# Capped attention and feed-forward on one core: attention regrouped by pairs of heads, with half-height score matmuls

### Which function is being tuned?

```
q, k, v: (4, 12, 448, 64) float32      w_in: (768, 2048)   w_out: (2048, 768)
scores = q @ k.T / 8 ;  scores = cap * tanh(scores / cap)
attn = exp(scores - max) / sum         x = (attn @ v), heads side by side: (1792, 768)
h = x @ w_in ;  g = where(h > 0, h, exp(min(h, 0)) - 1) ;  out = g @ w_out
```

### What was edited?

The unit of attention becomes one key tile of a pair of heads. The q of both heads is transposed together into 128 rows, and so is k; each is split once. A score tile takes, for each head, three matmuls of 64 rows (high by high, high by low, low by high); head 0 uses rows 0 to 63 and head 1 rows 64 to 127, they write to different PSUM banks, and they alternate in the program. The rounding of probabilities moves from VectorE to ScalarE; the low parts of probabilities, v and weights, and the normalising of batch 0, move from GpSimd to VectorE. In batch 0 three probability buffers are used, and the values follow the scores by two units. The attention units are spread over the first 26 of the 28 chunks. The diff, cut:

```diff
+ITEMS = [("h", t) for t in range(KF)] + [("y", c, h) for c in range(CO) for h in range(2)]
+LAST_PV = 25
+def steps(r):
+    if r == 0:
+        return [([u], None) for u in range(UNITS)]
+    at = [[] for _ in ITEMS]
+    if r < B:
+        for u in range(UNITS):
+            at[u * 26 // UNITS].append(u)
+    return list(zip(at, ITEMS))
...
         def _(pe):
+            def turn_qk(n, y_turns):
+                wait(pe, y_rows_ready, y_turns)
+                pe.wait_ge(q_loaded, 32 * (n + 1))
+                wait(pe, q_lo_ready, n)
                 for c in range(NT):
+                    last = nc.tensor.transpose(t_ps[0][:, c * T:(c + 1) * T],
+                                               q_nat[:, c, :, :].rearrange("p h d -> p (h d)"), ident[0:T, 0:T])
+                last.then_inc(q_turned, 1)
...
-            def scores(b, s, u):
...
-                for j in range(2):
-                    c = 2 * u + j
-                    keys = k_stack[i][:, c * T:(c + 1) * T]
-                    nc.tensor.matmul(s_ps[0:T, j, 0:S], keys, q_his[i][:, :], start=True, stop=False)
-                    last = nc.tensor.matmul(s_ps[0:T, j, 0:S], keys, q_los[i][:, :], start=False, stop=True)
+            def scores(m):
+                n, c = m // NT, m % NT
+                i = n % 2
+                if c == 0:
+                    pe.wait_ge(q_lo_ready, n + 1)
+                    pe.wait_ge(k_lo_ready, n + 1)
+                wait(pe, tanh_ready, m)
+                keys = slice(c * T, (c + 1) * T)
+                for t, (kk, qq) in enumerate(((k_hi, q_hi), (k_hi, q_lo), (k_lo, q_hi))):
+                    for h in range(2):
+                        rows = slice(h * D, (h + 1) * D)
+                        last = nc.tensor.matmul(s_ps[0:T, h, 0:S], kk[i][rows, keys], qq[i][rows, :],
+                                                start=t == 0, stop=t == 2)
                 last.then_inc(scores_ready, 1)
...
+            for r in range(1, B + 1):
+                for k, (units, item) in enumerate(steps(r)):
+                    for u in units:
+                        scores(r * UNITS + u)
+                        if u % NT == 1 and qk_turns < TOTAL:
+                            turn_qk(qk_turns, y_turns)
+                            qk_turns += 1
+                    if item[0] == "h":
+                        hidden(r - 1, item[1])
+                    else:
+                        output(r - 1, item[1], item[2])
...
+                    for u in units:
+                        if u:
+                            prob_v(r * UNITS + u - 1)
...
         def _(act):
+            def split_qk(n):
...
+                nc.scalar.copy(q_hi[i][:, :], t_ps[0][:, 0:S]).then_inc(q_hi_ready, 1)
+                act.wait_ge(k_turned, n + 1)
+                nc.scalar.copy(k_hi[i][:, :], t_ps[1][:, 0:S]).then_inc(k_hi_ready, 1)
...
+                if m >= UNITS:
+                    act.wait_ge(prob_ready, m + 1)
+                    act.wait_ge(pv_done, m - 1)
+                    nc.scalar.copy(prob_hi[m % 2][:, :, :], prob[m % 2][:, :, :]).then_inc(prob_hi_ready, 1)
...
         def _(dve):
+            def low_qk(n):
+                i = n % 2
+                dve.wait_ge(q_hi_ready, n + 1)
+                nc.vector.tensor_sub(q_lo[i][:, :], t_ps[0][:, 0:S], q_hi[i][:, :].bitcast(F32)).then_inc(q_lo_ready, 1)
+                dve.wait_ge(k_hi_ready, n + 1)
+                nc.vector.tensor_sub(k_lo[i][:, :], t_ps[1][:, 0:S], k_hi[i][:, :].bitcast(F32)).then_inc(k_lo_ready, 1)
+            def low_prob(m):
+                dve.wait_ge(prob_hi_ready, m - UNITS + 1)
+                nc.vector.tensor_sub(prob_lo[m % 2][:, :, :], prob[m % 2][:, :, :],
+                                     prob_hi[m % 2][:, :, :].bitcast(F32)).then_inc(prob_lo_ready, 1)
+            def low_weights(w):
+                dve.wait_ge(w_hi_ready, w + 1)
+                nc.vector.tensor_sub(w_half(w, 1), w_raw_view(w), w_half(w, 0).bitcast(F32)).then_inc(w_lo_ready, 1)
...
         def _(pool):
-            def split_v(b, s):
...
-            def low_prob(b, s, u):
...
-            def low_weights(w):
...
-            def finish(j):
```

More of the change, by code:

```diff
@@ L47 @@
 PAIRS = H // 2
+TOTAL = B * PAIRS
+UNITS = NT * PAIRS
 HALF = KF // 2
@@ L52, with chunk_after @@
 LEAD = 3
[L57 to L64, removed]
-WARM_FIRST, WARM_SPLIT = 16, 26
-def chunk_of(item):
[L74 to L83, removed]
+VC = D + 2
+WARM_FIRST, WARM_SPLIT = 16, 26
+ITEMS = [("h", t) for t in range(KF)] + [("y", c, h) for c in range(CO) for h in range(2)]
[8 more added lines that the diff above has]
+    return list(zip(at, ITEMS))
+def chunk_of(item):
+    return item[1] if item[0] == "h" else KF + 2 * item[1] + item[2]
+def chunk_after(m, w, lead):
     if w + lead < CHUNKS:
@@ L112, in attention_feed_forward @@
         ident = sb("ident", [P, P])
[L114 to L120, removed]
+        q_nat = sb("q_nat", [T, NT, 2, D])
+        k_nat = sb("k_nat", [T, NT, 2, D])
+        v_nat = sb("v_nat", [T, 2, NT, D])
+        q_hi = [sb(f"q_hi{i}", [P, S], F32R) for i in range(2)]
+        q_lo = [sb(f"q_lo{i}", [P, S], F32R) for i in range(2)]
+        k_hi = [sb(f"k_hi{i}", [P, S], F32R) for i in range(2)]
+        k_lo = [sb(f"k_lo{i}", [P, S], F32R) for i in range(2)]
+        v_hi = [sb(f"v_hi{i}", [T, 2, NT, P], F32R) for i in range(2)]
+        v_lo = [sb(f"v_lo{i}", [T, 2, NT, VC], F32R) for i in range(2)]
         prob = [sb(f"prob{u}", [T, 2, S]) for u in range(2)]
@@ L136, in attention_feed_forward @@
         y_cols = [sb(f"y_cols{i}", [P, S]) for i in range(2)]
-        y_rows = sb("y_rows", [T, NT, DM])
-        qk_ps = pb("qk_ps", [P, 512])
+        y_rows = sb("y_rows", [T, NT * DM])
+        y_view = y_rows[:, :].rearrange("p (c m) -> p c m", m=DM)
+        v_size = 2 * NT * P
+        v_whole = [y_rows[:, i * v_size:(i + 1) * v_size].rearrange("p (h c e) -> p h c e", h=2, c=NT)
+                   for i in range(2)]
+        prob_first = [prob[0][:, :, :], prob[1][:, :, :],
+                      y_rows[:, 2 * v_size:2 * v_size + 2 * S].rearrange("p (h s) -> p h s", h=2)]
         s_ps = pb("s_ps", [P, 2, 512])
@@ L142, in attention_feed_forward @@
         acc_ps = [pb(f"acc_ps{i}", [P, 512]) for i in range(2)]
-        yt_ps = pb("yt_ps", [P, 512])
+        t_ps = [pb(f"t_ps{i}", [P, 512]) for i in range(2)]
         cap_loaded = sem("cap_loaded")
@@ L148, in attention_feed_forward @@
         ones_ready = sem("ones_ready")
-        v_sides_ready = sem("v_sides_ready")
         ident_zero = sem("ident_zero")
         ident_ready = sem("ident_ready")
[L152 to L156, removed]
+        q_loaded = sem("q_loaded")
+        k_loaded = sem("k_loaded")
+        v_loaded = sem("v_loaded")
+        v_whole_loaded = [sem(f"v_whole_loaded{i}") for i in range(2)]
+        q_turned = sem("q_turned")
+        k_turned = sem("k_turned")
+        q_hi_ready = sem("q_hi_ready")
+        k_hi_ready = sem("k_hi_ready")
+        q_lo_ready = sem("q_lo_ready")
+        k_lo_ready = sem("k_lo_ready")
         scores_ready = sem("scores_ready")
@@ L188, in wait @@
         def wait(eng, s, value):
-            if not isinstance(value, int) or value > 0:
+            if value > 0:
                 eng.wait_ge(s, value)
         block = ctx.enter_context(nc.Block())
[L195 to L206, removed]
         def w_cols(w):
@@ L218, in w_half, with probs, load_qk, load_v_whole @@
             return w_pair[w % RING][:, half, 0:w_cols(w)]
+        def probs(m):
+            return prob_first[m % 3] if m < UNITS else prob[m % 2][:, :, :]
         @block.sync
         def _(sp):
[L223 to L238, removed]
+            def load_qk(n):
+                b, j = n // PAIRS, n % PAIRS
+                wait(sp, q_turned, n)
+                for h in range(2):
+                    sp.dma_start(q_nat[:, :, h, :], q_rows[b, 2 * j + h]).then_inc(q_loaded, 16)
+                wait(sp, k_turned, n)
+                for h in range(2):
+                    sp.dma_start(k_nat[:, :, h, :], k_rows[b, 2 * j + h]).then_inc(k_loaded, 16)
+            def load_v_whole(n):
+                wait(sp, pv_done, 4 * (n - 1))
+                for h in range(2):
+                    sp.dma_start(v_whole[n % 2][:, h, :, 0:D], v_rows[0, 2 * n + h]).then_inc(v_whole_loaded[n % 2], 16)
+            def load_v(n):
+                wait(sp, v_ready, n - PAIRS)
+                sp.dma_start(v_nat[:, :, :, :].rearrange("p h c d -> p h (c d)"),
+                             v_t[n // PAIRS, n % PAIRS]).then_inc(v_loaded, 16)
             def load_raw(w):
@@ L278, in weights @@
+                chunk = chunk_after(m, w, RING - 1)
                 if chunk and chunk[0] > 0:
                     fetch_split(*chunk)
[L281 to L307, removed]
@@ L309, in _, with inputs @@
-            batches(one_batch)
+            def inputs(n, c):
+                if c == 0 and PAIRS < n + 1 < TOTAL:
```

(225 more changed lines are left out.)

370 lines of the change are left out of this document (64 added, 306 removed).

### What did one profiled run look like?

How to read it: one execution, slowest core, us unless ns; L and a number is a source line. 1 busy time by engine, 2 the same in 40 slices (tenths; PEclk the granted TensorE clock), 3 DMA queues, 4 the chain that set the end, 5 groups by cost and what they waited for, 6 DMA issues and landing times.

```text
span 770.4 us, 9432 instructions
## 1 busy us (share of the span) xinstructions
PE 728.9 (95%) x3546; PEld 642.4 (83%) x3546; DVE 518.2 (67%) x716; ACT 355.6 (46%) x478; POOL 267.8 (35%) x163
## 2 busy tenths in 40 slices
PE   7969897988899998999999998999999999999997
PEld 6545587877799988999999997999999998999996
DVE  4759887888876687888855475879875466554000
ACT  5959565555565535445645433554644541110000
POOL 2212165555775743333433341423343351000000
PEclk8989899999999999999999998999999999999999
DMA  5252447657476577556545436655655426667542
GB/s 121 54 159 60 95 163 237 205 186 229 145 265 221 204 252 215 164 171 221 190 144 182 156 106 180 198 182 187 205 166 164 158 94 201 229 216 272 206 179 71
DMA packets 118236, 135.88 MB, mean 176 GB/s; under 512 B 69328, under 2 KB 94352, under 8 KB 112048
## 3 DMA queue, kind: packets, MB, share of 16 engines
q1 hardware_dynamic: 117232, 131.16, 52.8%
q0 software_dynamic: 960, 4.13, 2.0%
HBM read 104.60 MB, written 30.67 MB: 176 GB/s over the span
## 4 chain that ended last, share of the span: by engine, by line
PE 81%; DVE 10%; DMA 5%; SPq 2%; issue 1%; ACT 1%; POOL 1%; DVEq 0%
PE acc_ps L378 19%; PE acc_ps L379 19%; PE acc_ps L380 19%; PE s_ps L337 4%; PE s_ps L338 4%; DMA qk_nat<-in_k 4%; PE o_ps L351 3%; PE o_ps L366 3%; PE o_ps L367 3%; PE o_ps L368 3%; DVE g_hi L666 3%; PE qk_ps L326 2%; PE yt_ps L416 1%; DVE q_los L588 1%; SPq L229 1%
## 5 line engine op out<-in xcount | busy, mean ns | idle before, releaser
L767 POOL TENSOR_TENSOR prob_lo<-prob,prob_hi 112x896 fp32r<-112x896 f32 x72 | 158.7, 2205 | 132.9 <-DVE prob_hi L603 132.9
L378 PE MATMUL acc_ps<-x_hi,w_pair 128*128 128x448 f32 x384 | 145.1, 378 | 14.9 <-DVE g_lo L668 12.2
L379 PE MATMUL acc_ps<-x_lo,w_pair 128*128 128x448 f32 x384 | 143.7, 374 | 0.0
L380 PE MATMUL acc_ps<-x_hi,w_pair 128*128 128x448 f32 x384 | 143.2, 373 | 0.0
L378 PE MATMUL acc_ps<-g_hi,w_pair 128*128 128x448 f32 x384 | 141.6, 369 | 0.0
L379 PE MATMUL acc_ps<-g_lo,w_pair 128*128 128x448 f32 x384 | 141.1, 368 | 0.0
L380 PE MATMUL acc_ps<-g_hi,w_pair 128*128 128x448 f32 x384 | 141.0, 367 | 0.0
L492 ACT ACTIVATE prob<-s_ps,tanh_scale 112x896 f32<-112x896 f32 x84 | 84.7, 1009 | 69.1 <-PE s_ps L338 67.9
L521 ACT ACTIVATE e_sb<-acc_ps 128x448 f32<-128x448 f32 x64 | 34.8, 544 | 150.6 <-PE acc_ps L380 150.4
L378 PEld LDWEIGHTS acc_ps<-x_hi,w_pair 128*128 128x128 f32 x384 | 74.6, 194 | 23.9 <-POOL w_pair L773 10.1
L495 ACT ACTIVATE prob<-prob,cap_sb 112x896 f32<-112x896 f32 x84 | 87.8, 1045 | 2.7
(11 more groups left out here) (56 smaller groups left out, 1058.5 us busy)
## 6 DMA issues: line engine op xcount, KB each, us to landing
w_pair<-w_split SPq DMA_DIRECT2D x48, 768.0 KB, 4.8
w_pair<-w_split SPq DMA_DIRECT2D x36, 1024.0 KB, 5.0
w_split<-w_pair SPq DMA_DIRECT2D x16, 768.0 KB, 5.4
w_split<-w_pair SPq DMA_DIRECT2D x12, 1024.0 KB, 6.5
w_raw<-in_moe_w_in SPq DMA_DIRECT2D x16, 384.0 KB, 3.8
w_raw<-in_moe_w_out SPq DMA_DIRECT2D x12, 512.0 KB, 4.4
qk_nat<-in_q SPq DMA_DIRECT2D x48, 112.0 KB, 4.8
qk_nat<-in_k SPq DMA_DIRECT2D x48, 112.0 KB, 4.8
```

The lines of the kernel that those rows point to most:

```text
L378: nc.tensor.matmul(acc[:, 0:S], wh, rows_hi(a), start=first and a == 0, stop=False)
L379: nc.tensor.matmul(acc[:, 0:S], wh, rows_lo(a), start=False, stop=False)
L380: last = nc.tensor.matmul(acc[:, 0:S], wl, rows_hi(a), start=False, stop=final and a == blocks - 1)
L767: nc.gpsimd.tensor_tensor(prob_lo[u][:, :, :], prob[u][:, :, :], prob_hi[u][:, :, :].bitcast(F32), ALU.subtract).then_inc(prob_lo_ready, 1)
```

### How fast was the old version?

| what | value |
|---|---|
| time, median of 3 runs | 771.23 us (769.63 to 771.39) |
| the profiled execution | 772.25 us, span 770.4 us |
| TensorE matmul busy | 728.9 us, 95% |
| VectorE busy | 518.2 us, 67% |
| ScalarE busy | 355.6 us, 46% |
| GpSimd busy | 267.8 us, 35% |
| mean granted TensorE clock | 0.973 |
| chain that ended last | TensorE 81%, VectorE 10%, DMA 5% |

### What happened to the run time?

New time over old: 1.0105, so slower.

The changed kernel takes 778.65 us (776.3 to 782.35) against 771.31 us before: ratio 1.0105, with an interval of 1.0071 to 1.0140. It is slower by about 1%, where 3% faster was forecast.

A forecast was written before the change was run, and what follows sets the result against it. The prediction took TensorE to set the time almost everywhere, with VectorE holding it up in batch 1's stage. Its terms: 771.2 - 11 (stall) - 8 (batch 0) - 7 (scores) = 745 us, range 729 to 775 us.

The forecast's parts named there:

- VectorE's stall in batch 1's stage goes: Batch 1's stage: emptying GpSimd removes most, not all, of TensorE's stall on VectorE (12.2 us of g_lo waits); -11 us.
- the two engines slow each other: Batch 1's stage: GpSimd and VectorE hinder each other where GpSimd works hardest; a VectorE rounding averages 0.94 us.
- an undisturbed rounding: VectorE in batch 1's stage: a rounding should cost about 0.6 us but averages 0.94 us.
- Batch 0 gets shorter: Batch 0's attention: wider splits, fewer steps between engines, and copies and rounds off the path; -8 us.
- wider splits and fewer steps: Batch 0: part of the reason given for its -8 us, the steps being those between engines.
- The scores gain 2.4 us a stage: Interleaved stages: 144 half-height matmuls, side by side, replace 96 full-height; half the gain kept, -7 us for three.
- the strongest counter-case: Scores: half-height matmuls run one after another, 9.7 us more per stage, batch 0 gains little; 786 us in all.
- paid for changing between full and half height: Scores: allowance for height changes on TensorE, taking half the side-by-side gain and leaving 2.4 us a stage.
- the height term: Scores on TensorE: the cost of changing between full and half height, allowed for as half the side-by-side gain.

### Why was the prediction wrong?

The forecast was 745 us, with 729 to 775 us as the range; the measured 778.65 us is outside it and in the other direction. The main cause of the slower outcome is the sharing of PSUM banks, the buffers that matmuls and transposes write and other engines read: the change makes TensorE wait, at two places above all, until another engine has emptied banks that it needs next. With both waits taken away, by queuing some splits earlier and by using idle banks in batch 0, the same changed kernel takes 747.69 us, 0.9683 of the kernel before. The step that failed is the path of the forecast: it set both waits at nothing, and without them the kernel takes 31.0 us less. The change of array height is the second cause, 11.7 us by the run without it, where a gain of 7 us was forecast. That the kernel without the two waits comes near 745 us is luck: the scores lost, and batches 0 and 1 gained more than forecast, some 10 and 21 us where 8 and 11 were named.

- **VectorE's stall in batch 1's stage goes, -11 us: right, and too small.** With GpSimd empty the rounding of the hidden values fell from 939 to 394 ns on average, the waits for the hidden values' low parts (12.2 us) went, all of them and not most, and the stage took 190.0 us in place of 205.1, although 6.3 us of the new bank waits lie in it. Of the gain, 4.3 us are waits for loads of q and k that went too; the forecast had not named them. The reason given, that the two engines slow each other, was borne out: with the probabilities' low parts alone back on GpSimd, the low weights on VectorE went from 947 to 1750 ns. The rounding stayed at 394 ns there; that GpSimd had slowed it in the kernel before is read from that kernel's timeline, where one rounding lasted 5.66 us beside three GpSimd instructions, and no run put these back beside it. The 0.6 us that the forecast took for an undisturbed rounding was too much: it takes 0.39 us.
- **Batch 0 gets shorter, -8 us: wrong, the stage grew by 6.0 us.** The step counted operations and not banks. Before, the heads took turns in two output banks; now a pair takes both at once, so the next pair's first value matmul waits until VectorE has made four copies: five stops of 1.9 us, 9.6 us in all, with a lower granted clock behind four of the five (a mean of 0.73 from 40 to 45 us). With the even pairs in two idle accumulator banks the stage went from 92.3 to 76.1 us and the whole kernel fell by 13.8 us. A shortening was there behind this wait, 10.1 us against the kernel before, but not only for the reason given, wider splits and fewer steps: before, TensorE waited 6.3 us in this stage for a load of q and k, and such a stop is gone. How the 10.1 us divide was not measured.
- **The scores gain 2.4 us a stage, -7 us: wrong in sign.** The two heads do run side by side, 0.20 us for a pair, so the strongest counter-case named ahead, that they would run one after another, did not happen. The size that failed is what was to be "paid for changing between full and half height", set at half of the gain: it is 0.39 us a block (the six score matmuls between full-height work), 24 blocks a stage, 9.4 us, and the three slots against four give back only 4.9 us. With four full-height matmuls in place of the six (the third product left out) the kernel took 11.7 us less; with six full-height ones, in a single run, 14.7 us more, and in both the longer starts around a block were gone. The Trainium skill, page "TensorEngine Tiling (Array Packing)", section "Tiling Modes", says that a change of tiling mode drains TensorE; the trace agrees that a change costs time, 0.10 us on each of two starts on the way in and two on the way out, and does not show whether TensorE runs empty.
- **No term: the output's transposes wait for q and k.** The old kernel had a bank for each; the changed one shares two banks, so the output's transposes wait until ScalarE and VectorE have split the q and k just transposed into them, and these splits were queued behind a unit's tanh, exp, rounding and low part and, after these, a reciprocal and at times low weights and a split of x: 12.8 us of waits over the interleaved stages, each as long as this second part. With the splits queued ahead of that part the waits vanished and the kernel fell by 17.4 us to 761.21 us. That is more than the waits themselves; the granted clock of 0.69 for 4 us after one of them can explain a part of the excess, and how much was not measured. The shift of low parts to VectorE had fed this wait: with the probabilities' low parts back on GpSimd, in a single run, it fell to 7.3 us and the kernel to 773.45 us. A third wait on the shared banks, 4.4 us in two stops of q's transposes, was in no run taken away.

The size of the height term is not closed to the last microsecond: by the timeline a block of four full-height matmuls would save 0.19 us, 13.8 us over the 72 interleaved blocks, and the run gave 11.7 us.

### What carries over to other kernels?

When a change regroups work, redraw the table of who holds which PSUM bank until which copy, and walk it in queue order: in this kernel two such waits were worth 31 us, more than the 24 us by which the change beats the kernel before without them. Such a wait was cured here by queuing the engine's reading of the bank earlier, and by banks that are idle in that stage, without touching the arithmetic. By the figures of this case, running two half-height matmuls side by side pays only if a block between two changes of height is long: here a change there and back cost 0.39 us, about two matmuls of 448 columns, and the block saved one.

### What did the runs show of the hardware that was not expected?

- A pair of half-height matmuls in different row halves and PSUM banks takes one slot of 0.20 us, and each change between half and full height stretches two starts from 0.20 to 0.30 us.
- A VectorE cast of 0.39 us took 5.66 us in the kernel before, while GpSimd worked through three subtractions; the operation with an operand in PSUM beside it (scalar_tensor_tensor, 625 ns) has the same mean in the kernel before, in the changed one and with the low parts back on GpSimd.
- After TensorE stood still for a few us the granted clock was at times lower for the work behind it: 0.69 from 248 to 252 us, with TensorE fully busy. After the stop that ended at 214.73 us it was not lower: the four us from 215 us ran at 1.00.
